# Delta-rule attention and two MLPs: the residual's products of four batches in one burst over three banks, and v scaled in steps 10 to 13

**Profile.** One profiled execution on the slowest core, in us unless ns is written; L12 is line 12 of the kernel. 1 busy time (PEld: TensorE's weight loads), 2 busy tenths in 40 slices (PEclk: granted clock), 3 DMA queues, 4 the chain that ended last, 5 costly groups with the idle time before them and its releaser, 6 DMA issues.

```text
span 1010.4 us, 23261 instructions
## 1 busy us (share of the span) xinstructions
PE 973.5 (96%) x9598; PEld 792.0 (78%) x9598; DVE 626.8 (62%) x1514; ACT 485.3 (48%) x760; POOL 60.0 (6%) x36
## 2 busy tenths in 40 slices
PE   4599998999999999999999999999999999999998
PEld 4477877787788887788878788878788878888887
DVE  6967799635687644677754578754568864433433
ACT  5346664743654533554443464363365353344432
POOL 4002200220100000020000020000020000000000
PEclk9699999999999999999999999999999999999999
DMA  9036767866675755665854777664766565576662
GB/s 318 32 89 231 261 227 252 278 232 210 209 192 168 215 158 157 216 204 143 253 152 123 249 211 193 199 173 128 243 192 192 167 172 143 146 224 194 191 198 65
DMA packets 71016, 191.93 MB, mean 190 GB/s; under 512 B 8192, under 2 KB 16384, under 8 KB 69376
## 3 DMA queue, kind: packets, MB, share of 16 engines
q1 hardware_dynamic: 70912, 190.44, 61.4%
HBM read 160.53 MB, written 29.88 MB: 188 GB/s over the span
## 4 chain that ended last, share of the span: by engine, by line
PE 89%; DVE 7%; ACT 2%; issue 2%; DMA 1%; ACTq 0%; DVEq 0%; SPq 0%
PE y_ps L1132 38%; PE h_ps L1113 37%; PE slot L1073 3%; PE slot L958 2%; PE slot L1042 2%; PE slot L1026 1%; PE y_ps L942 1%; DVE lanes L810 1%; PE slot L1052 1%; DVE inv_lane L816 1%; PE slot L961 1%; PE slot L1083 1%; ACT w_hl L643 1%; DVE w_hl L876 1%; DMA kq_t<-k_t 1%
## 5 line engine op out<-in xcount | busy, mean ns | idle before, releaser
L1132 PE MATMUL y_ps<-g_hi,w_hl 128*128 128x512 f32 x1152 | 363.9, 397 | 0.0
L1113 PE MATMUL h_ps<-x_hi,w_hl 128*128 128x512 f32 x1152 | 357.3, 394 | 5.6 <-DVE g_sb L892 3.1
L1113 PEld LDWEIGHTS h_ps<-x_hi,w_hl 128*128 128x128 f32 x1152 | 212.5, 188 | 51.4 <-issue 8.0
L1132 PEld LDWEIGHTS y_ps<-g_hi,w_hl 128*128 128x128 f32 x1152 | 210.6, 188 | 46.3 <-issue 1.3
L659 ACT CAST g_hi<-g_sb 128x512 fp32r<-128x512 f32 x192 | 119.2, 621 | 264.4 <-DVE g_sb L892 156.3
L1132 PE MATMUL y_ps<-g_lo,w_hl 128*128 128x512 f32 x576 | 224.6, 390 | 0.0
L1113 PE MATMUL h_ps<-x_lo,w_hl 128*128 128x512 f32 x576 | 221.2, 391 | 0.0
L901 DVE TENSOR_TENSOR g_lo<-g_sb,g_hi 128x512 fp32r<-128x512 f32 x192 | 132.8, 692 | 99.3 <-ACT g_hi L659 97.9
L1132 PEld LDWEIGHTS y_ps<-g_lo,w_hl 128*128 128x128 f32 x576 | 108.1, 188 | 23.5
L1113 PEld LDWEIGHTS h_ps<-x_lo,w_hl 128*128 128x128 f32 x576 | 108.2, 188 | 22.7
L892 DVE TENSOR_TENSOR g_sb<-h_ps,e_sb 128x512 f32<-128x512 f32 x96 | 66.0, 687 | 93.3 <-ACT e_sb L654 92.3
(11 more groups left out here) (127 smaller groups left out, 832.0 us busy)
## 6 DMA issues: line engine op xcount, KB each, us to landing
w_hl<-w_parts SPq DMA_DIRECT2D x320, 384.0 KB, 3.3
w_parts<-w_hl SPq DMA_DIRECT2D x32, 768.0 KB, 4.8
kq_t<-k_t SPq DMA_DIRECT2D x6, 1024.0 KB, 6.4
w_raw<-w_in SPq DMA_DIRECT2D x32, 192.0 KB, 2.5
w_raw<-w_out SPq DMA_DIRECT2D x32, 192.0 KB, 3.3
kq_t<-q_t SPq DMA_DIRECT2D x6, 1024.0 KB, 6.6
v_sb<-v_tok SPq DMA_DIRECT2D x6, 768.0 KB, 6.4
k_sb<-k_tok SPq DMA_DIRECT2D x6, 768.0 KB, 6.4
```

The source lines that it names most:

```text
L1113: last = nc.tensor.matmul(h_ps[s % 2][:], w_hl[:, 0, ring, w, c * P:(c + 1) * P], x[:, m, c, :], start=(c, n) == order[0], stop=(c, n) == ...
L1132: last = nc.tensor.matmul(y_ps[c][:], w_hl[:, 1, ring, w, cols], g[:, g_buffer(s), :], start=f == 0 and n == 0, stop=f == FC - 1 and n == 2)
```

**Timings so far.**

- time, median of 3: 1012.87 us (1011.74 to 1012.95)
- the profiled execution: 1012.18 us, span 1010.4 us
- PE (TensorE matmul) busy: 973.5 us (96%)
- PEld (weight load) busy: 792.0 us (78%)
- DVE (VectorE) busy: 626.8 us (62%)
- ACT (ScalarE) busy: 485.3 us (48%)
- chain that ended last: PE 89%, DVE 7%, ACT 2%
- residual's matmuls (L1026): x160, median 275 ns
- residual's subtracts (L838): x20 of 128x384, median 554 ns
- scaling of v on VectorE (L796): x20 of 128x384, median 552 ns
- TensorE idle until g_sb (L892), 150 to 180 us: 3.1 us in 2 waits
- TensorE idle in all, 180 to 1010 us: 2.0 us in 3 waits

**Task.**

```python
k_n = k / (np.linalg.norm(k, axis=-1, keepdims=True) + 1e-06)
for t in range(S):
    y[:, :, t] = np.einsum('bhd,bhde->bhe', q[:, :, t], state)
    v_old = np.einsum('bhde,bhd->bhe', state, kt)
    state = state + bt[:, :, :, None] * np.einsum('bhd,bhe->bhde', kt, vt - v_old)
...
h = x @ w_in
g = np.where(h > 0.0, h, alpha * (np.exp(np.minimum(h, 0.0)) - 1.0))
x = g @ w_out
...
h = x @ w_in
g = h * (1.0 / (1.0 + np.exp(-1.702 * h)))
return (g @ w_out).astype(np.float32)
```

**Modification.** The residual of a block had four slots, one for each batch (384 columns in a bank of 512): batches 0 and 1 ahead of the second product of step 14, batch 2 behind that of step 15, batch 3 between the matmuls of step 16. Now the 1536 columns fill three banks, and all products stand together behind the second product of step 15 and ahead of the first product of step 16. A bank's edge cuts pairs of heads on TensorE (18 products for 16) and heads on VectorE (7 subtracts for 4). VectorE reads bank 0 in step 16 and banks 1 and 2 in step 17; before, it read batches 0 and 1 in step 15 ahead of the casts of x_lo, batch 2 behind them, batch 3 in step 16. v of batches 2 and 3 is scaled in steps 12 and 13, before in 15 and 16.

```diff
-RESID_BEFORE = 2
+RESIDS = 3
...
-    at[FC - 1] = [("resid", b) for b in range(RESID_BEFORE + 1)]
-    at[FC] = [("resid", b) for b in range(RESID_BEFORE + 1, B)]
+    at[FC] = [("resid", 0)]
+    at[FC + 1] = [("resid", n) for n in range(1, RESIDS)]
...
-    for b in range(RESID_BEFORE):
+    for b in ALL:
         at[VALUES + b].append(("values", b))
 
-    at[FC - 1] = (at[FC - 1][:RESID_BEFORE] + at[FC - 1][-2:-1] + [("values", RESID_BEFORE)]
-                  + at[FC - 1][RESID_BEFORE:-2] + at[FC - 1][-1:])
-    at[FC] = [x for b in range(RESID_BEFORE + 1, B) for x in (("values", b), ("resid", b))] + at[FC][B - RESID_BEFORE - 1:]
...
+def resid_parts(n, unit):
+
+    at, end = n * TOK, (n + 1) * TOK
+    first, last = -(-at // unit) * unit, end // unit * unit
+    return [slice(a, b) for a, b in ((at, first), (first, last), (last, end)) if a < b]
...
                     ps = filled(dve, "resid", i, it)
-                    dve.wait_ge(values_ready, it * B + i + 1)
-                    nc.vector.tensor_tensor(u_sb[:, heads, 0:D], v_sb[:, heads, :],
-                                            ps[:, 0:HD].rearrange("p (h e) -> p h e", e=D),
-                                            ALU.subtract).then_inc(slot_read_dve, 1)
+                    dve.wait_ge(values_ready, it * B + B)
+                    for part in resid_parts(i, D):
+                        first, last = divmod(part.start, D)[0], -(-part.stop // D)
+                        cols = slice(part.start - first * D, part.stop - (last - 1) * D) if last == first + 1 else slice(0, D)
+                        done = nc.vector.tensor_tensor(
+                            u_sb[:, first:last, cols], v_sb[:, first:last, cols],
+                            ps[:, part.start - i * TOK:part.stop - i * TOK].rearrange("p (h e) -> p h e", h=last - first), ALU.subtract)
+                    done.then_inc(slot_read_dve, 1)
...
-                        if left >= 1:
-                            for stage, i in SCHEDULE[s][RESID_BEFORE + 1:-1]:
-                                attention(stage, i, it + 1)
...
-                    for a in range(PAIRS_B):
-                        p = PAIRS_B * i + a
-                        last = nc.tensor.matmul(ps[:, a * 2 * D:(a + 1) * 2 * D], kq_t[:, p, 0, :], state[:, p, :],
-                                                start=True, stop=True)
-                        if a == PAIRS_B - 1:
-                            last.then_inc(slot_filled, 1)
-                        yield
+                    for part in resid_parts(i, 2 * D):
+                        for at in range(part.start, part.stop, 2 * D):
+                            p, end = at // (2 * D), min((at // (2 * D) + 1) * 2 * D, part.stop)
+                            last = nc.tensor.matmul(ps[:, at - i * TOK:end - i * TOK], kq_t[:, p, 0, :],
+                                                    state[:, p, at - p * 2 * D:end - p * 2 * D], start=True, stop=True)
+                    last.then_inc(slot_filled, 1)
...
-                        before, after = ((SCHEDULE[s][:RESID_BEFORE], SCHEDULE[s][RESID_BEFORE:]) if left >= 1
-                                         else ([], []))
-                        for _ in stages_beside(before, it + 1):
-                            pass
                         for _ in second_product(s - 1, it):
                             pass
                         for _ in second_product(s, it):
                             pass
-                        for _ in stages_beside(after, it + 1):
-                            pass
+                        for n in range(RESIDS if left >= 1 else 0):
+                            for _ in attention("resid", n, it + 1):
+                                pass
                         for _ in first_product(FC, it):
                             pass
```

More of the change, by code:

```diff
@@ L223 @@
 PRODUCTS = {"sourc": 0, "clear": 0, "lanes": 0, "norms": 0, "value": 0, "place": 0, "colum": 0, "inver": 0, "gram": 0.5,
-            "resid": PAIRS_B}
+            "resid": 0}
 def products(stage, i):
@@ L246, in halves @@
     if s == FC - 1:
-        return stages[:RESID_BEFORE + 1], stages[-1:]
+        return stages[:-1], stages[-1:]
     counts = [products(*x) for x in stages]
@@ L1009, in attention @@
                     r, batches = i
-                    source = [("sweep", i)] if r else [("resid", b) for b in batches] * (it > 0)
+                    source = [("sweep", i)] if r else [("resid", n) for n in range(RESIDS)] * (it > 0)
                 elif stage == "sweep":
@@ L1090, in stages_beside @@
                 for stage, i in stages:
-                    yield from attention(stage, i, it)
+                    if stage != "resid":
+                        yield from attention(stage, i, it)
             def first_product(s, it):
```

**Effect.** The kernel now needs 1.2% more time.

The changed kernel takes 1024.53 us (1023.7 to 1026.78) against 1012.57 us (median of four executions): ratio 1.0122, 95% interval 1.0109 to 1.0134, about 12 us slower. Its profiled execution took 1024.13 us, with a span of 1022.4 us. VectorE is busy for 626.7 us as before. The other 7.5 us of the span are waiting.

The account below looks back on a forecast made before the run. TensorE, 96% busy, was taken to bound the kernel, with VectorE setting the pace in part of block 0. 1012.9 + 4 (four steady blocks) + 3.8 (block 0) = 1020.7, taken as 1019.8 us for possible VectorE regain; range 1014.5 to 1022.5 us.

Parts of the forecast that it names:

- the two places of the loss: Block 0, +3.8 us, and the four steady blocks, about 1.0 us each from a new TensorE wait and narrow products.
- the step on block 0: Block 0: moved scalings delay g_lo of step 15 by 1 us, then 3.55 us of residual; g_sb of step 19 +3.8 us.
- the price of a wait and of the burst in the later blocks: Steady blocks: new wait of 0.8 to 1.0 us, with narrow products about 1.0 us each, 4 us over four.
- its own sum of 1020.7 us: Whole kernel: 1012.9 + 4 + 3.8 = 1020.7 us; taken as 1019.8 us as VectorE may regain some.
- The wait for g_sb of step 19 in later blocks: Steady blocks: g_sb of step 19 ends near 334.7 us, TensorE wants it at 333.9 us; new wait 0.8 to 1.0 us.
- The burst, forecast as 3.55 us by narrow records that cost less: TensorE's residual: 36 records, 28 wide and 8 narrow, 3.55 us against 3.4 us, +0.15 us per block.
- Seven subtracts as about 2.3 us: VectorE before g_sb of step 19: three of about 0.6 us, four of about 0.12 us, replacing 1.1 us; +1.2 us.
- The strongest way to the other side: VectorE catches up before step 19, no wait opens: 1012.5 us; chances 0.06 faster, 0.10 within 0.2%.

**Why the prediction was wrong: right side, too small.**

The forecast was slower, 1019.8 us, with a range up to 1022.5 us; it is 1024.53 us. The direction and the two places of the loss were right. What failed is the size: the step on block 0 above all, where the loss was forecast as 3.8 us and measured as 6.7 us, then the price of a wait and of the burst in the later blocks (4 us forecast, 5.2 us measured). The forecast had also taken 0.9 us off its own sum of 1020.7 us for time that VectorE might regain; no run shows such a gain.

The main cause of the loss is the residual's seven subtracts on VectorE in steps 16 and 17, in a stretch where it has no spare time until g_sb of step 19. With them alone moved behind the casts of x_lo at the end of step 15, where VectorE has 5.4 us of idle time in block 1, the kernel took 1017.33 us and not 1024.53 us: 7.2 us of 12 us. Two other parts make up the rest. The scalings of v in steps 12 and 13 cost 2 us alone (kernel before with only these moved: 1014.7 us against 1012.45 us). The burst cut over three banks, with VectorE's work out of its way, cost 1.3 to 1.7 us (1013.78 us, ratio 1.0017). Taken one after the other, by ratios times 1012.6 us: 12.4 us for the whole change; 4.9 us once the subtracts are moved; 2.7 us once the scalings also stand ahead of the columns; 1.7 us once they too are out of steps 12 and 13. Each of these differences carries about 1 us of noise.

- **Block 0, forecast as 3.8 us: the step that failed.** It lost 6.7 us. The forecast let the moved scalings delay g_lo of step 15 by their own 1 us; it was 3.0 us. It counted the work of the two scalings but did not follow what their place at the end of a step's list does to the list: the last group of columns is no longer held back to fill the gap between g_sb and g_lo, and VectorE is idle for 0.69 us in each of two steps ahead of g_lo. TensorE waited 2.7 and 0.9 us for g_lo at steps 14 and 15. With the longer burst behind that, g_sb of step 16 came 5.6 us later, where 2.7 us were forecast. The stretch from there to g_sb of step 19 grew by 0.9 us, where about 1.1 us were forecast. With the subtracts moved, putting the scalings ahead of the columns as well took the kernel from 1017.33 us to 1015.37 us.
- **The wait for g_sb of step 19 in later blocks, forecast as 0.8 to 1.0 us: right in size, in part by luck.** It is 0.9 us in each of four blocks. Measured in block 1 from the end of the second product of step 13, g_sb of step 16 started 1.3 us later and not 0.9 us, and the stretch behind it grew by 0.9 us and not 1.2 us; the two misses nearly cancel. Before, g_sb of step 19 was done 1.1 us before TensorE wanted it (332.67 and 333.74 us). The longer stretch takes 0.9 us of that. Another 0.96 us go because TensorE gets from g_sb of step 16 to the product that needs g_sb of step 19 sooner (13.62 us where nothing makes it wait, 14.58 us before): four pairs of residual products (0.78 us) no longer stand between the products of layer two.
- **What follows such a wait: a term that the forecast left out.** From the end of the wait to the first solve TensorE needs 6.59 us, where it needed 6.12 us before, and 6.12 us again in a kernel without the wait. So a wait costs 1.4 us, 5.5 us over four blocks, where 3.2 to 4 us were forecast. The four later blocks together lost 5.2 us: these waits and the burst (1.3 us), less about 1.5 us of other waits of TensorE in blocks 1 and 2, which the trace of the changed kernel no longer has.
- **The burst, forecast as 3.55 us by narrow records that cost less: wrong in size.** 36 records took 3.99 us, 0.111 us each, as 16 wide ones took 1.76 us, 0.110 us each: a product of 32 or 64 columns takes as long as one of 96. This adds 0.59 us to the three pieces and not 0.15 us. Fewer interruptions of the wide products gave 0.26 us back, net 0.33 us per block. The Trainium skill, "TensorE: Matmul & The Clock Gate", section "LDWEIGHTS (loading the stationary operand)", puts the time of a weight load down to its columns (number of columns / 1.2 in ns, an estimate of 107 ns for 128). The trace is near that: every record here has a load of 128 columns, and behind the first of a burst the loads start 110 to 112 ns apart in block 1. That the load is what sets this distance is an inference.
- **Seven subtracts as about 2.3 us: near.** They took 0.7 and 1.4 us, 2.1 us. The four small ones, forecast as 0.12 us each, lie between 171 and 190 ns, and the three large ones take up to 659 ns. The Trainium skill, "VectorE: DVE Perf Modes", section "The TRN2 errata", says that each instruction pays a fixed latency and gives (N + 151) / 0.96 ns for fp32 tensor_tensor: estimates of 174, 191 and 657 ns for 16, 32 and 480 elements, and the trace agrees.
- **The clock, not in the forecast, and small in net.** In block 0 the changed kernel waits 2.41 us until 178.62 us, and its next nine matmuls take 3.53 us (to 182.15 us); before, nine matmuls behind a wait of 2.19 us took 2.16 us (172.08 to 174.24 us). The granted clock is 0.89 from 172 to 180 us and 1.00 in the same place before, a mix of the two levels, 1.2 and 2.4 GHz. These matmuls take 1.4 us more, but most of that was not lost: before, TensorE waited another 0.88 us for g_sb of step 20 two products later, and now it does not. Now that g_sb is done at 183.74 us, and the product that needs it starts at 184.21 us; 0.14 us lay between them before, so the low clock costs an estimated 0.3 us here.
- **The strongest way to the other side, that VectorE catches up before step 19: did not come.** With subtracts in that stretch, no later block was without the wait. Its figure of 1012.5 us does not follow from the forecast's own terms either: with 3.8 us in block 0 and 0.15 us for the products in four more blocks, no new wait would have meant about 1017.3 us.

**What to carry to other kernels.**

Price moved work by the stretch it moves into. The same seven subtracts cost 7.2 us over five blocks where VectorE's next result is awaited, and made no wait in the later blocks where that engine idles. A wait that opens costs more than its own length: 1.4 us for 0.9 us here. In a schedule built from lists, compare the order of instructions and not only the set of them: an item appended to a list can switch off a rule that looks at the last item. And cutting products at the edges of banks adds narrow products that took as long as wide ones here, 0.11 us a record, so count products, not columns.

**What the runs showed of the hardware that was not expected.**

- Products of 32, 64 and 96 columns, each with a weight load of 128 columns, came at the same distance, 0.111 us per record.
- TensorE's granted clock fell behind short waits, and not behind each of them. With the scalings ahead of the columns it was 0.91 behind 1.92 us of idle time (140 to 150 us) and 0.87 behind 1.72 us (390 to 400 us); with the scalings behind the casts it was 0.83 behind 2.41 us (170 to 180 us). Behind 2.19 us in the kernel before, behind 1.96 us with the scalings ahead of the columns and the subtracts moved, and behind 2.69 us in the changed kernel (140 to 150 us) it stayed at 1.00. So the length of a wait alone did not decide it. A kernel that has such waits also spread more: 1021.99 to 1026.8 us with the scalings ahead of the columns, against 1011.5 to 1013.45 us for the kernel before in the same session. That the clock makes this spread is an inference from single traces.
- A small subtract of 16 columns takes 171 ns and one of 480 takes 659 ns, 3.9 times as long for 30 times the elements.
